# Transposed probability blocks in three whole banks, the hash constant as a row of ones, and another order within each tile

**Profiler page.** How to read it: one execution, slowest core, us unless ns; L and a number is a source line. 1 busy time by engine, 2 the same in 40 slices (tenths; PEclk the granted TensorE clock), 3 DMA queues, 4 the chain that set the end, 5 groups by cost and what they waited for, 6 DMA issues and landing times.

```text
span 664.2 us, 10644 instructions
## 1 busy us (share of the span) xinstructions
PE 645.1 (97%) x3516; PEld 554.8 (84%) x3516; DVE 464.5 (70%) x903; ACT 364.5 (55%) x731; POOL 159.5 (24%) x136
## 2 busy tenths in 40 slices
PE   8889999999999999999999999999999899999998
PEld 5788898999989898888888888888888788888886
DVE  4878888988898995986556555576666655554553
ACT  5677777777777795765445444465555222222222
POOL 4256677656676651000000000000000000000000
PEclk9999999999999999999999999999999999999999
DMA  7768677686877521222000000011110000000001
GB/s 211 197 159 215 152 209 181 159 207 178 212 175 201 152 67 30 95 96 65 0 1 0 1 2 0 17 47 48 48 49 17 0 17 16 32 18 16 33 16 48
DMA packets 26468, 56.21 MB, mean 85 GB/s; under 512 B 6464, under 2 KB 9024, under 8 KB 26432
## 3 DMA queue, kind: packets, MB, share of 16 engines
q1 hardware_dynamic: 26000, 55.58, 31.3%
q10 hardware_dynamic: 432, 0.17, 0.1%
HBM read 25.41 MB, written 3.19 MB: 43 GB/s over the span
## 4 chain that ended last, share of the span: by engine, by line
PE 86%; issue 4%; DVE 3%; ACT 2%; POOL 2%; DMA 1%; SPq 1%; DVEq 0%; POOLq 0%
PE h L355 10%; PE out L1191 10%; PE probs_t L803 7%; PE acc L1048 7%; PE acc L1049 7%; PE acc L1050 7%; PE pv_out L820 6%; PE h L337 6%; PE h L338 6%; PE h L336 6%; PE scores L794 4%; PE scores L795 4%; PE y_t L1178 2%; ACT probs L594 1%; DVE marks L677 1%
## 5 line engine op out<-in xcount | busy, mean ns | idle before, releaser
L687 DVE TENSOR_SCALAR_CACHE_REDUCE junk<-scores 128x768 bf16<-128x768 f32 x96 | 91.7, 956 | 20.7 <-PE scores L795 17.4
L725 DVE TENSOR_TENSOR pt_lo<-probs_t,pt_hi 128x384 fp32r<-128x384 f32 x192 | 98.8, 550 | 4.3 <-ACT pt_hi L642 4.0
L1078 POOL TENSOR_TENSOR st<-st 128x1 f32<-128x1 f32 x12 | 6.6, 551 | 394.5 <-DVE st L1137 394.5
L925 ACT ACTIVATE u_sb<-h 128x512 f32<-128x512 f32 x48 | 28.7, 598 | 112.5 <-PE h L338 112.5
L594 ACT ACTIVATE probs<-scores,nmax 128x768 f32<-128x768 f32 x96 | 86.9, 906 | 2.4 <-DVE junk L687 2.4
L803 PE MATMUL probs_t<-id_sb,probs 128*128 128x128 f32 x576 | 81.3, 274 | 4.1 <-DVE pt_lo L725 2.4
L820 PE MATMUL pv_out<-pt_hi,v_hl 128*128 128x256 f32 x288 | 79.2, 304 | 0.0
L803 PEld LDWEIGHTS probs_t<-id_sb,probs 128*128 128x128 f32 x576 | 67.0, 140 | 14.5 <-ACT probs L594 8.6
L820 PE MATMUL pv_out<-pt_lo,v_hl 128*128 128x256 f32 x288 | 72.6, 282 | 0.0
L642 ACT ACTIVATE pt_hi<-probs_t 128x384 fp32r<-128x384 f32 x96 | 47.2, 492 | 39.0 <-PE probs_t L803 38.9
L794 PE MATMUL scores<-k_hl,q_hh 128*128 128x384 f32 x192 | 65.8, 342 | 2.0 <-ACT probs L594 0.6
(11 more groups left out here) (127 smaller groups left out, 1554.4 us busy)
## 6 DMA issues: line engine op xcount, KB each, us to landing
w_raw<-in_w SPq DMA_DIRECT2D x16, 512.0 KB, 3.9
qk_raw<-in_qk_t SPq DMA_DIRECT2D x15, 384.0 KB, 4.6
q_hh<-qk_hi SPq DMA_DIRECT2D x30, 192.0 KB, 3.8
w_raw<-in_w SPq DMA_DIRECT2D x16, 256.0 KB, 2.6
v_raw<-in_v SPq DMA_DIRECT2D x16, 192.0 KB, 2.8
q_lm<-qk_lo SPq DMA_DIRECT2D x16, 192.0 KB, 4.3
k_hl<-qk_lo SPq DMA_DIRECT2D x16, 192.0 KB, 4.4
moved<-pv_sb SPq DMA_DIRECT2D x16, 192.0 KB, 3.0
```

Of the source, the lines that this page charges most:

```text
L687: nc.vector.tensor_scalar(junk[:, j % 2], ps[j % 2][:, :, 0:HALF], -SCALE, None, ALU.mult, ALU.min, accum_out=nmax[:, j % 2:j % 2 + 1]).th ...
L725: nc.vector.tensor_tensor(pt_lo[:, gg, 3 * b:3 * b + 3, c, :], ptr[b][:, 0:3, :], pt_hi[:, gg, 3 * b:3 * b + 3, c, :], ALU.subtract).then_ ...
```

**Starting point.**

- median of three runs: 667.55 us
- profiled execution: its time, its span: 666.4 us, 664.2 us
- busy: TensorE, VectorE, ScalarE, GpSimd: 645.1, 464.5, 364.5, 159.5 us
- same, from 30 to 330 us of the span (300 us): 290.69, 251.42, 216.89, 141.27 us
- granted TensorE clock: 1.00 throughout
- TensorE waits, whole span: hash product for the marks: 4.1 us in 14 waits
- TensorE waits: transposes for `pt_lo`; for the exponential: 2.4 us in 8; 0.7 us in 1
- TensorE waits: first `y_t` for the normalised tile y: 2.2 us in 1

**Computes.**

```python
q_bits = (einsum('bhsd,dk->bhsk', q, proj) > 0)          # 6 bits; k_bits likewise
mask = q_bucket[:, :, :, None] == k_bucket[:, :, None, :]
scores = np.where(mask, scale * q @ k.T, -1e9)
scores = scores - np.max(scores, axis=-1, keepdims=True)
attn = np.exp(scores) / (sum(exp(scores)) + 1e-09)
x = attn @ v                                             # then to 1536 x 512
h = x @ w_in;  x = (h * tanh(softplus(h))) @ w_out       # 512 -> 2048 -> 512
h = x @ w_in2; out = layer_norm(h * softmax(h)) * g_ln @ w_out2   # 512 -> 1024 -> 512
```

**Change tried.** The six transposed blocks of each of the two tiles of a pair (twelve) now fill three whole banks of four: g=0 holds blocks 0 to 3 of the even tile, g=1 blocks 4 and 5 of the even and 0 and 1 of the odd tile, g=2 blocks 2 to 5 of the odd tile. Each bank is copied and subtracted as one instruction of 512 columns, three of each a pair in place of four of 384. The two banks in PSUM take turns (`bank_of`). The constants of the codes come from a row of ones in `bits` (row 32) instead of a bias operand. In each tile TensorE now issues scores, products with v, hash, transposes. In the last stage `h2(2)` is issued first, and the first normalisation stands ahead of the second row maximum.

```diff
+            def bank_of(jj, g):
+                return (3 * (jj // 2) + g) % 2
+            def fills(t, jj, g):
+                return 9 * t + (3 * (jj // 2) + g) // 2
...
 # ScalarE
+                    if jj % 2 == 0:
+                        upto(s_te, act, QT * t + jj // 2)
+                    else:
+                        upto(s_tr[bank_of(jj - 2, 2)], act, fills(t, jj - 2, 2) + 1)
...
+                def probs_hi(t, jj, g):
+                    b = bank_of(jj, g)
+                    act.wait_ge(s_tr[b], fills(t, jj, g) + 1)
+                    nc.scalar.activation(blocks(pt_hi, jj, g), bankful(jj, g), ACT.Copy).then_inc(s_ph[b], 1)
...
-                            nc.scalar.activation(pt_hi[:, gg, 0:3, c, :], ptr[0][:, 0:3, :],
-                                                 ACT.Copy).then_inc(s_ph[0], 1)
-                            act.wait_ge(s_tr[1], n + 1)
-                            nc.scalar.activation(pt_hi[:, gg, 3:6, c, :], ptr[1][:, 0:3, :],
-                                                 ACT.Copy).then_inc(s_ph[1], 1)
+                                probs_hi(t, jj, 0)
+                            else:
+                                probs_hi(t, jj, 1)
+                                probs_hi(t, jj, 2)
...
 # VectorE
-                    nc.vector.tensor_scalar(bits[:], pm[:, 0:HALF], 0.0, None,
+                    nc.vector.tensor_scalar(bits[0:BITROWS], pm[0:BITROWS, 0:HALF], 0.0, None,
                                             ALU.is_gt).then_inc(s_bit, 1)
...
-                                            bias_sb[:, 0:1], bias_sb[:, 1:2], ALU.add,
-                                            ALU.max).then_inc(s_mk, 1)
+                                            -EPS, None, ALU.max).then_inc(s_mk, 1)
...
+                def probs_lo(t, jj, g):
+                    b = bank_of(jj, g)
+                    dve.wait_ge(s_ph[b], fills(t, jj, g) + 1)
+                    nc.vector.tensor_tensor(blocks(pt_lo, jj, g), bankful(jj, g), blocks(pt_hi, jj, g),
+                                            ALU.subtract).then_inc(s_pl[b], 1)
...
+                            if j == 0 and not first:
+                                mark(i + 1, 1)
                             row_max(n + 2, jj)
...
-                            if j == 5:
-                                mark(i + 2, 0)
...
+                            if j % 2 == 0:
+                                probs_lo(t, jj, 0)
+                            else:
+                                probs_lo(t, jj, 1)
+                                if j == 5:
                                     row_sums(i, h)
+                                probs_lo(t, jj, 2)
...
+                            if j == 4:
+                                mark(i + 2, 0)
...
 # TensorE
+                def transposes(t, jj):
+                    pe.wait_ge(s_exp, 2 * QT * t + jj + 1)
+                    odd = jj % 2
+                    plan = [(0, 1, 0), (1, 1, 1), (2, 2, 0), (3, 2, 1), (4, 2, 2), (5, 2, 3)] if odd else [
+                        (0, 0, 0), (1, 0, 1), (2, 0, 2), (3, 0, 3), (4, 1, 2), (5, 1, 3)]
+                    for kt, g, at in plan:
+                        b = bank_of(jj, g)
+                        if (kt, g) in ((0, 0), (4, 1), (2, 2)):
+                            upto(s_pl[b], pe, fills(t, jj, g))
+                        last = nc.tensor.transpose(ptr[b][:, at, :], probs[:, odd, P * kt:P * kt + P], id_sb[:])
...
+                def pv(t, jj, half):
+                    if jj < 0:
+                        t, jj = t - 1, jj + 2 * QT
...
-                        pe.wait_ge(s_pl[1], 2 * g + 2)
+                        for k in (1, 2):
+                            pe.wait_ge(s_pl[bank_of(jj, k)], fills(t, jj, k) + 1)
...
-                            transposes(n, jj, 0)
-                            transposes(n, jj, 1)
+                            if j == 3:
+                                bit_sums(i + 2, 0)
+                            pv(t, jj - jj % 2 - 2, j % 2)
+                            if j == 3:
+                                bit_sums(i + 2, 1)
+                            if j in (1, 2) and first:
+                                code_sums(i + 1, j - 1)
+                            if j in (4, 5):
+                                code_sums(i + 2, j - 4)
+                            transposes(t, jj)
...
-                            pv(g, gi, gs, gg, j % 2)
...
 # last stage, VectorE
+                    if t == 0:
+                        norm(t)
                     if t + 1 < NT:
                         row_max2(t + 1)
-                    norm(t)
+                    if t > 0:
+                        norm(t)
...
 # last stage, TensorE
+                h2(pe, 2)
                 for t in range(NT):
-                    if 2 <= t + 1 < NT:
+                    if 3 <= t + 1 < NT:
                         h2(pe, t + 1)
...
 # constants
+        codes[BITROWS, half, 0:NCODES] = A * (1 - pop)
+        codes[BITROWS, half, NCODES:2 * NCODES] = -pop
```

More of the change, by code:

```diff
@@ L42 @@
 SCALE = float(DH) ** -0.5
-BIG = float(2 ** 100)
-KROW = 32
+A, EPS = float(2 ** 120), float(2.0 ** -40)
+BITROWS = 32
 FIRST_PAD = 96
@@ L69, in exists, with build @@
     return not isinstance(n, int) or 0 <= n < count
-def build(nc, qk_t, v, proj, w1, w2, g_ln, ident, bit_codes, code_bias, inv_rows, out):
+def build(nc, qk_t, v, proj, w1, w2, g_ln, ident, bit_codes, inv_rows, out):
     with ExitStack() as top:
@@ L101, in build @@
         c_zero = sem("pool_consts_set")
+        c_one = sem("ones_row_set")
         c_phi = sem("proj_hi_ready")
@@ L126, in build @@
         s_exp = sem("act_exp")
+        s_te = sem("pe_even_probs_read")
         s_tr = [sem("pe_probs_t0"), sem("pe_probs_t1")]
@@ L155, in build @@
             bits = sb(att, "bits", [P, HALF], F32R)
-            p_hi = sb(att, "p_hi", [P, 2, P + DH], F32R)
-            p_lo = sb(att, "p_lo", [P, 2, P + DH], F32R)
+            p_hi = sb(att, "p_hi", [P, 2, P], F32R)
+            p_lo = sb(att, "p_lo", [P, 2, P], F32R)
             codes_raw = sb(att, "codes_raw", [P, 2, P], F32)
@@ L168, in build @@
             junk = sb(att, "junk", [P, 2, 2, HALF], BF16)
-            proj_raw = sb(att, "proj_raw", [P, 2, KROW + NBITS], F32)
-            bias_sb = sb(att, "bias_sb", [P, 2], F32)
+            proj_raw = sb(att, "proj_raw", [P, 2, BITROWS], F32)
             nmax = sb(att, "nmax", [P, 2], F32)
@@ L365, in code_bank, with blocks, bankful @@
                 return pm[:, 0:HALF]
+            def bank_of(jj, g):
+                return (3 * (jj // 2) + g) % 2
+            def fills(t, jj, g):
+                return 9 * t + (3 * (jj // 2) + g) // 2
+            def blocks(tile, jj, g):
+                gg = (jj // 2) % 2
+                if g == 0:
+                    return tile[:, gg, 0:4, 0, :]
+                if g == 2:
+                    return tile[:, gg, 2:6, 1, :]
+                first = tile[:, gg, 0, 1, :]
+                return bass.AP(first.tensor, first.offset, [first.ap[0], [7 * P, 2], [2 * P, 2], [1, P]])
+            def bankful(jj, g):
+                b = ptr[bank_of(jj, g)]
+                return b[:].rearrange("p (a c) n -> p a c n", a=2) if g == 1 else b[:]
             @block.sync
@@ L494, in _ @@
                 nc.gpsimd.memset(rowsum[:], 1e-9).then_inc(c_zero, 1)
+                nc.gpsimd.memset(bits[:].bitcast(F32), 0.0).then_inc(c_zero, 1)
+                pool.wait_ge(c_zero, 5)
+                nc.gpsimd.memset(bits[BITROWS:BITROWS + 1].bitcast(F32), 1.0).then_inc(c_one, 1)
                 def split_v(i, s, head):
@@ L583, in _, with exp @@
                 act.dma_start(codes_raw[:], bit_codes).then_inc(c_first, 16)
-                act.dma_start(bias_sb[:], code_bias).then_inc(c_first, 16)
                 act.preload_act_table_set("natural_log_exp_and_others")
-                def exp(n, i, j):
+                def exp(t, jj):
+                    if jj == 2 * QT:
+                        t, jj = t + 1, 0
+                    n, i = 2 * QT * t + jj, 2 * t + jj // QT
                     if not exists(n, NQ):
@@ L590, in exp @@
                     act.wait_ge(s_max, n + 1)
-                    upto(s_tr[1], act, n - 1)
-                    if j % QT == 0:
-                        upto(s_den, act, i - 1)
-                    nc.scalar.activation(probs[:, j % 2].rearrange("p (a n) -> p a n", a=2),
-                                         ps[j % 2][:, :, 0:HALF], ACT.Exp, bias=nmax[:, j % 2:j % 2 + 1],
-                                         scale=SCALE, accum_out=rowsum[:, j // QT, j % QT, 0:1]).then_inc(s_exp, 1)
+                    if jj % 2 == 0:
+                        upto(s_te, act, QT * t + jj // 2)
+                    else:
+                        upto(s_tr[bank_of(jj - 2, 2)], act, fills(t, jj - 2, 2) + 1)
+                    if jj % QT == 0:
+                        upto(s_den, act, i - 1)
```

(91 more changed lines are left out.)

**Estimate beforehand.** TensorE was taken to bound the attention stage. From 667.5 us, 43 were added for new waits, 5 taken off for old waits and 2 for the last stage: 703 us, range 689 to 714.

**After the run.** Change in run time: +6.0%.

| | before | after |
|---|---|---|
| median | 667.42 us (4 runs) | 707.36 us (4 runs, 706.83 to 708.27) |
| ratio to before, 95% interval | | 1.0604 [1.0586, 1.0623] |
| profiled execution: its time, its span | 666.4, 664.2 us | 708.27, 706.5 us |
| first product of the first feed-forward layer behind the last products with v | at 260.34 us | at 304.49 us |
| from there to the end of the span | 403.9 us | 402.0 us |

The change made the kernel slower by 40 us. In the two profiled executions, whose spans differ by 42.3 us, the attention stage became 44.15 us longer (304.49 − 260.34) and the rest 1.9 us shorter. TensorE's own work is the same: 3516 matmul instructions in both.

What follows compares the result with a forecast made beforehand.

Steps and rivals of the forecast that it cites:

- TensorE bounds attention at full clock, so a new wait is paid in full.: Attention stage: TensorE is busy for nearly the whole stage at full granted clock, so every new wait is paid in full.
- TensorE comes to the products 1.27 us after the transposes began.: Each pair in attention: only transposes (0.57 us) and the next scores (0.70 us) precede half 0 of the products.
- The banks are ready 2.2 us after.: Banks g=1 and g=2 of a pair: g=1 copied by 1.0, g=2 by 1.5, its rest subtracted by 2.2 us.
- 0.92 us in 47 pairs make 43 us.: Products with v wait about 0.9 us once a pair, in all but the last of 48 pairs: 43 us added.
- 5 us of old waits return.: TensorE's waits of the hash product for marks (4.1 us) and transposes for banks or exp (3.1 us) may shrink: 5 us.
- The last stage gains 2 us.: Last stage: the second-layer product brought forward covers the 2.2 us wait for the first normalised tile; 2 us less.
- Packing saves ScalarE work off the path and changes nothing else.: ScalarE's bank copies in attention: three of 512 instead of four of 384 save some 0.3 us a pair, off the path.
- The other side: both banks are emptied in the 1.27 us.: ScalarE and VectorE empty both banks within 1.27 us, so nothing waits: 658 us; chance of faster 0.04.

**Why the prediction was right, and where its terms were off.**

The prediction said 703 us, from 689 to 714, and 707.36 was measured. The main cause of the 40 us is the one it named: the new order issues a pair's products with v right behind the scores that follow the pair's last transposes, before ScalarE has copied the transposed banks and VectorE has subtracted from them, so TensorE loses about 1.1 us in each of 47 pairs. With TensorE's order alone put back in the changed kernel, the time was 660.3 us, against 707.4; with the new order alone put into the kernel before, it was 712.7 us, against 666.6. The number is nearer than its terms are: two of them were too small, a loss by about 12 us and a gain by about 5. That they cancel in part is luck.

- *TensorE bounds attention at full clock, so a new wait is paid in full.* Right. One subtraction more in the chain, of about 0.6 us a pair, cost 29.8 us, although VectorE, which ran it, was busy only two thirds of the span.
- *TensorE comes to the products 1.27 us after the transposes began.* Nearly: 0.57 us for transposes and 0.70 for scores was the estimate, 1.36 (180.17 to 181.53) was read. The step from the first to the second scores product behind transposes takes 0.25 us instead of 0.175.
- *The banks are ready 2.2 us after.* This is the term that was mis-sized: the products started 2.44 us after. The prediction let the last subtraction start when ScalarE's second copy had ended (1.5 us). In the trace VectorE is the later one: it is still at the subtraction of the bank before, so the chain is one copy and two subtractions, not two copies and one subtraction. With the prediction's own 0.55 us for a copy and 0.65 us for a subtraction that path gives 0.44 + 0.55 + 2 × 0.65 = 2.29 us. Those two figures were halves of two merged instructions that overlapped. In the chain the copy counts whole (0.61 us), the first subtraction counts to the start of the second (0.61), the second counts whole (0.69), and the hand-over to TensorE takes another 0.09.
- *0.92 us in 47 pairs make 43 us.* By the sum of late starts it is 1.14 us in 46 of them and 2.0 us in one, 54.7 us in all: the forecast was about 12 us too little.
- *5 us of old waits return.* The sum of late starts outside these products fell by about 10 us. But the share given to the hash product's wait for the marks didn't come: 4.1 us in 14 waits before and after. What went were the transposes' waits for banks and for the exponential (3.1 us before), which are also gone with the new order alone, and the smaller losses of the steps from scores to transposes and from the hash to scores, which the new order doesn't have. That the transposes find their banks free because they start later is a reading, not tested.
- *The last stage gains 2 us.* Right: 403.9 to 402.0 us from the end of attention on, and the 2.2 us wait for the first normalised tile is gone.
- *Packing saves ScalarE work off the path and changes nothing else.* The copies did fall, from 94.2 to 85.8 us in all, but this step missed the rest. In the new order copies and subtractions are on the path, and larger ones lengthen it: with the new order and the banks of three blocks the products lost 37.2 us behind scores, with the packed banks 52.7 us. With the old order put back the same packing brings no loss. There the packed banks, the marks' new place and the new last stage together gave 660.3 us, a ratio of 0.9917 [0.9881, 0.9954] to before. Of these 6.3 us about 2 are the last stage's. How the other 4 divide between the banks and the marks was not tried; TensorE's waits for the marks (4.1 us) and most of those for a bank (2.4 to 0.7 us) are gone in that run.
- *The other side: both banks are emptied in the 1.27 us.* It was excluded by the length of the instructions alone: copy, subtraction, subtraction are 0.61 + 0.61 + 0.69 us even with both engines free.

Perfetto Trace Analysis of the Trainium skill (section Optimizing Scalar/DVE Operations) holds both sides of this trade: grouping into larger operations can help a saturated engine, while breaking instructions up may let work be completed sooner where an engine that isn't saturated causes bubbles on others. The traces fit the second and show the first only as busy time, since VectorE was not saturated (70% of the span before). Fewer, larger instructions cut VectorE's subtractions from 192 of 0.55 us to 144 of 0.69, 105.7 to 99.1 us in all. But where they stood in a chain that TensorE waited for, the smaller ones let the products start 2.17 us after the transposes and the larger ones 2.47.

**What to carry to other kernels.**

When a product is moved in the issue order of the engine that sets the time, add up what the engine does between producing an operand's source and using it, and compare it with the chain through the other engines; here 2.64 us of cover became 1.36 against a chain of 2.44. Follow each path through the other engines and take the longest. Take an instruction at full length where another engine waits for its end, and at its start-to-start distance where the next of the same engine follows it, and add the hand-overs. If the order is wanted for another reason, issue the product one step later, which (with one copy on ScalarE moved along) gave back 37 of the 40 us here; then look for the next operand that comes too late.

**What the runs showed of the hardware.**

- Whole-bank work on ScalarE and VectorE has two durations. A single copy of 512 columns takes 0.60 us and a single subtraction 0.69; of two in a row the second starts 0.49 or 0.60 us after the first (1.08 and 1.29 us for the two). A row marked x2 therefore gives less than twice what one costs in a chain.
- The granted clock stayed at 1.00 in the changed kernel, although TensorE paused for about 1 us every 5.3 to 7.3 us, 47 times from 18.7 to 294.7 us of the span.
- A stall hides what comes after it. With the products' wait taken away by a tile more of distance, the hash product's wait for the bits appeared (8.0 us). With the old order put back there were waits for the next head's split q and k (4.0 us) and for a transfer of the marks (1.7 us). The changed kernel shows none of the three.
